# GpSimd's check of unit 1 moved behind the three chunks of unit 0

**Profiler page.** How to read it: one execution, slowest core, us unless ns; L and a number is a source line. 1 busy time by engine, 2 the same in 40 slices (tenths; PEclk the granted TensorE clock), 3 DMA queues, 4 the chain that set the end, 5 groups by cost and what they waited for, 6 DMA issues and landing times.

```text
span 1085.1 us, 16152 instructions
## 1 busy us (share of the span) xinstructions
PE 953.3 (88%) x6304; PEld 864.8 (80%) x6304; DVE 641.9 (59%) x1084; ACT 558.7 (51%) x893; POOL 36.8 (3%) x76
## 2 busy tenths in 40 slices
PE   0046559969999989999999999999999999999998
PEld 0035558869889989899999999888888888888886
DVE  6835476668677786777874457544534434444443
ACT  8425474664686667867664367532434233242332
POOL 0120010010100101001010000000000000000000
PEclk9996698989999999999999999999999999999999
DMA  7462072081370823707135035200101010010000
GB/s 259 141 126 72 6 87 97 19 150 59 52 161 19 147 70 49 167 20 116 56 47 84 1 110 162 65 1 1 59 1 59 1 33 25 1 59 1 30 1 30
DMA packets 35681, 71.67 MB, mean 66 GB/s; under 512 B 4208, under 2 KB 20720, under 8 KB 35568
## 3 DMA queue, kind: packets, MB, share of 16 engines
q1 hardware_dynamic: 32304, 60.90, 21.7%
q0 software_dynamic: 3264, 9.44, 6.4%
HBM read 42.01 MB, written 9.44 MB: 47 GB/s over the span
## 4 chain that ended last, share of the span: by engine, by line
PE 72%; DMA 10%; DVE 7%; issue 5%; ACT 4%; POOL 1%; SPq 0%; ACTq 0%; DVEq 0%; POOLq 0%
PE hps L1054 10%; PE acc L1074 10%; PE hps L1056 10%; PE hps L1055 10%; PE acc L1076 10%; PE acc L1075 10%; DMA kT<-kq 8%; PE aps L1005 5%; PE aps L1034 4%; PE aps L1027 2%; POOL kT L563 1%; PE aps L1009 1%; ACT L590 1%; DMA kT<-t_d 1%; DMA stage<-w_in_dram 1%
## 5 line engine op out<-in xcount | busy, mean ns | idle before, releaser
L898 DVE SCALAR_TENSOR_TENSOR sp<-hps,sp 128x384 f32<-128x384 f32 (+1 forms) x224 | 136.3, 608 | 60.8 <-ACT sp L684 51.7
L691 ACT ACTIVATE sp<-hps 128x512 f32<-128x512 f32 x96 | 57.5, 599 | 222.4 <-PE hps L1056 222.4
L909 DVE TENSOR_SCALAR gh<-sp 128x512 fp32r<-128x512 f32 x96 | 41.0, 427 | 202.1 <-PE acc L1076 202.1
L1005 PE MATMUL aps<-qT,kT 96*128 96x128 f32 x384 | 59.9, 309 | 98.7 <-DMA kT<-kq 89.1
L1005 PEld LDWEIGHTS aps<-qT,kT 96*128 96x128 f32 x384 | 56.9, 221 | 101.6 <-issue 90.9
L1074 PE MATMUL acc<-gh,wb_h 128*128 128x384 f32 x384 | 134.5, 350 | 3.1 <-DVE gl L912 2.3
L1076 PE MATMUL acc<-gh,wb_l 128*128 128x384 f32 x384 | 128.8, 336 | 0.0
L1075 PE MATMUL acc<-gl,wb_h 128*128 128x384 f32 x384 | 128.7, 335 | 0.0
L1074 PE MATMUL acc<-gh,wa_h 128*128 128x512 f32 x288 | 112.0, 389 | 0.0
L1075 PE MATMUL acc<-gl,wa_h 128*128 128x512 f32 x288 | 112.0, 389 | 0.0
L1076 PE MATMUL acc<-gh,wa_l 128*128 128x512 f32 x288 | 112.0, 389 | 0.0
(11 more groups left out here) (131 smaller groups left out, 2026.2 us busy)
## 6 DMA issues: line engine op xcount, KB each, us to landing
stage<-w_in_dram SPq DMA_DIRECT2D x16, 384.0 KB, 4.0
stage<-w_out_dram SPq DMA_DIRECT2D x16, 384.0 KB, 3.4
vs<-v_in_dram SPq DMA_DIRECT2D x24, 224.0 KB, 2.9
qq<-qT_in_dram SPq DMA_DIRECT2D x8, 576.0 KB, 4.0
kq<-kT_in_dram SPq DMA_DIRECT2D x8, 576.0 KB, 5.2
y<-y_sb SPq DMA_DIRECT2D x24, 192.0 KB, 7.0
x_in<-y SPq DMA_DIRECT2D x6, 768.0 KB, 5.5
out_dram<-y_sb SPq DMA_DIRECT2D x18, 256.0 KB, 2.3
```

The source lines that it names most:

```text
L898: V.scalar_tensor_tensor(whole, hps[g % 3][:, 0:width(u)], 0.0, whole, ALU.max, ALU.add).then_inc(g_sum, 1)
L1005: last = MM(ps[:, h * P:(h + 1) * P], kT[0:D2, i * HG + h, at_time(c)], qT[0:D2, i * HG + h, at_time(c)], start=True, stop=True)
```

**Old kernel.**

- time, median of 3 runs: 1087.39 us (1083.75 to 1088.04)
- profiled execution: time, span: 1087.18 us, 1085.1 us
- granted TensorE clock, mean: 0.968
- TensorE busy: 953.3 us (88%)
- VectorE busy: 641.9 us (59%)
- ScalarE busy: 558.7 us (51%)
- GpSimd busy: 36.8 us (3%)
- the chain that ended last: PE 72%, DMA 10%, DVE 7%, issue 5%, ACT 4%, POOL 1%

**Computes.**

```python
def _attn_ref(q, k, v, a_re, a_im):
    mag = np.sqrt(a_re * a_re + a_im * a_im)
    scale = np.minimum(mag, 0.999) / (mag + 1e-06)
    a_re_n, a_im_n = (a_re * scale, a_im * scale)
    ...
    for t in range(S):
        ar, ai = (a_re_n[:, :, t, :, None], a_im_n[:, :, t, :, None])
        new_re = ar * S_re - ai * S_im
        new_im = ar * S_im + ai * S_re
        kv = np.einsum('bhd,bhe->bhde', k[:, :, t], v[:, :, t])
        S_re, S_im = (new_re + kv, new_im)
        y[:, :, t] = np.einsum('bhd,bhde->bhe', q[:, :, t], S_re)
...
def _moe_ref(x, w_in, w_out):
    h = x @ w_in
    g = np.maximum(h, 0.0) + np.log1p(np.exp(-np.abs(h)))
    return g @ w_out
...
def _moe2_ref(x, w_in, w_out):
    h = x @ w_in
    g = np.where(h > 0.0, h, np.exp(np.minimum(h, 0.0)) - 1.0)
    return g @ w_out
```

**Modification.** GpSimd's instruction stream has `check(CH)`, the check of pass 3 (unit 1), behind the three `general` of unit 0 instead of ahead of them. Nothing else differs.

```diff
@@ -570,9 +570,9 @@
             for part in PARTS[2:]:
                 for n in range(CH):
                     turn_k(n, part)
-            check(CH)
             for c in range(CH):
                 chain = general(c, chain)
+            check(CH)
             for what, *args in queue_times():
                 if what == "check":
                     check(args[0] + CH - 1)
```

**Outcome.** The edit saved 0.89% of the run time.

| | before | after |
|---|---|---|
| time, median | 1087.38 us (1083.75 to 1088.04, 6 runs) | 1077.59 us (1075.69 to 1078.97, 6 runs) |
| ratio, 95% interval | | 0.9911 (0.9893 to 0.9929) |
| profiled execution: time, span | 1087.18 us, 1085.1 us | 1078.97 us, 1076.9 us |

The medians are 9.8 us apart. TensorE's waits from 40 us on (engine line, releaser: us in total, times, longest) are, in the kernel before,

The account below looks back on a forecast made before the run. The ramp was taken as bound by GpSimd's late signal, then by ScalarE's softplus and unit 1 preparation. Softplus gains 8.65 + 0.90 = 9.5 us, so 1087.4 - 9.5 = 1077.9; predicted 1078 us, range 1074 to 1083.

Parts of the forecast that it names:

- the idle 16.7 us were a wait for `x_final`: Before the first `hidden` matmul at 120.38 us: TensorE's 16.68 us of idleness wait for GpSimd's `x_final`, held behind `check(3)`.
- `x_final` would come with unit 0's last chunk: GpSimd, unit 0: moved up, the three `general` find flags set; `x_final` comes with chunk 2, `hidden(0)` starts near 104 us.
- 16.5 us sooner for TensorE would count for only 9.5: ScalarE: `exp_up` holds the first softplus to about 115.0 us, 8.65 sooner; the second saves another 0.90; 9.5 us together.
- the gain would arrive whole: Turned k and all that follows move up 9.5 us; otherwise waits for units 1 to 3 take it back, ending near 1087.
- the three `general` fill the 5.7 us: GpSimd, from the reduction's end at 114.70 us to 120.38: three `general` of unit 0 take about 1.9 us each.
- a slower clock after TensorE's new gap: TensorE, after the new gap at 112 to 117 us: a slower clock could cost 1 to 2 us of the gain.

**Why the prediction was right, and which of its sizes was not.**

The cause is shown: at the first `hidden` TensorE waited last for `x_final`, the signal that no chunk of unit 0 has to be redone, and GpSimd gave it only after it had waited for unit 1's preparation, whose end on VectorE is the mark `bad`. The change puts that wait behind the signal. With TensorE's wait for that signal taken out and GpSimd's order left as it was, the kernel took 1074.6 us against 1088.25 us of the kernel before on the same chip, and the first softplus started 0.79 us after unit 1's `bad`, as with the change (0.80 us; before it, 9.58 us). The change itself brought 9.8 us (1087.38 to 1077.59 us).

- That the idle 16.7 us were a wait for `x_final`: right. The trace names no releaser, because GpSimd's `general`, the block that reads a chunk's flag and raises `x_final`, leaves no rows when nothing is redone; the reading came from the program and from what ended just before. That `x_final` would come with unit 0's last chunk was too late by over 20 us, which cost nothing, as `x_lo` comes with that chunk in any case.
- That 16.5 us sooner for TensorE would count for only 9.5: right, and it is the step that made the number. ScalarE's `exp_up`, a piece of unit 1's preparation, stands ahead of the first softplus and waits for VectorE in either order. The first softplus came 8.78 us sooner (8.65 predicted; the rows that it came from, 123.64 and 114.95, give 8.69) and the second 9.79 (9.55 predicted), counted from `bad`. When `exp_up` was put behind the two softplus as well, the transfers that turn k of unit 1 were issued 2.97 us sooner still.
- That the gain would arrive whole: right. Unit 1's k is turned 9.82 us sooner, and from there to the end the two executions took 937.6 and 937.1 us. The transfers took nothing back; they moved along. That the medians differ by just 9.8 us is closer than their interval (7.7 to 11.6 us) can promise.
- That the three `general` fill the 5.7 us between the end of GpSimd's reduction of `bad` and TensorE's start, about 1.9 us each: wrong. With the three replaced by raising their semaphores 0.58 us of it were left, so they took 5.1, and not evenly. It was 0.93 us with one behind the check, 3.23 with two and 5.67 with three: the first is nearly free and each further one takes 2.3 to 2.4 us. This error didn't touch the forecast, as the change takes all three out of the way, but it did spoil that for one `general` behind the check: 1083.5 us expected, 1080.6 measured.
- That a slower clock after TensorE's new gap could cost 1 to 2 us: the gap came and the clock fell, and nothing was lost. The gap was longer than said, 8.61 us where 112 to 117 had been named. At its end (119.15 us) the granted clock was 0.50, the lower level of 1.2 GHz. But it was 0.50 in the kernel before too, when TensorE came out of its gap of 16.68 us, and the stretch of slow matmuls ended near 125 us in both. And TensorE has slack here: at its next wait for an `add` (VectorE's sum behind a softplus), before the seventh `hidden`, it waited 0.17 us where it had waited 1.93 before, so the slow matmuls used up slack only.

That gap in the changed kernel, by stretches of 4 us (columns: length; busy us of PE, PEld, DVE, ACT and POOL, with the number of instructions; granted TensorE clock; DMA share; GB/s). The clock is still 1.00 while TensorE runs ahead, and falls to 0.50 in the gap. The kernel after, then the kernel before from its gap on:

```profile
108.00:112.00 4.00, 2.54 (x15) 2.22 (x13) 3.97 (x5) 0.00 (x0) 0.00 (x0) 1.00 0.74 274
112.00:116.00 4.00, 0.00 (x0) 0.00 (x0) 3.90 (x8) 0.15 (x1) 0.00 (x0) 0.83 0.00 0
116.00:120.00 4.00, 0.85 (x3) 0.85 (x4) 0.81 (x4) 3.87 (x8) 0.38 (x1) 0.50 0.00 0
```

```profile
112.00:116.00 4.00, 0.00 (x0) 0.00 (x0) 2.12 (x6) 1.16 (x1) 0.38 (x1) 0.50 0.00 0
116.00:120.00 4.00, 0.00 (x0) 0.00 (x0) 0.00 (x0) 0.00 (x0) 0.00 (x0) 0.50 0.01 4
120.00:124.00 4.00, 3.62 (x11) 3.65 (x12) 0.00 (x0) 0.36 (x1) 0.00 (x0) 0.50 0.01 2
```

Not tried: whether a larger part of the remaining gap could be filled by moving VectorE's first `add` ahead of unit 1's `bad` too.

**What to carry to other kernels.**

An engine with 3% busy time can still bound a stage: when a short signal stands behind a long wait in one in-order stream, its place in the stream sets the time, and the profile of this kernel showed it only as idle time without a releaser. Before counting such idle time as a gain, look in each consumer's stream for what stands ahead of the first dependent instruction and waits for something else; here that cut 16.5 us to 9.8. Between executions that drift by some microseconds, count from an event that the change can't move.

**What the runs showed of the hardware.**

A conditional block that is jumped over, with the read of its flag ahead of it, isn't free on GpSimd. From the end of the reduction to TensorE's start it was 0.58 us with the semaphores raised alone, 0.93 with one such block, 3.23 with two and 5.67 with three. So the first behind the wait added 0.35 us, and the second and third took 2.30 and 2.44 us, each with one packet of about 8 KB on an instruction queue. The read of the flag is in the first block as well, so it is not what makes the others long. That the first one's code was loaded during the wait is the likely reading, since one packet fewer than there are blocks comes before TensorE's start; it is argued and not shown, as the fetch itself wasn't varied. The Trainium skill, "Runtime: NRT & Kernel Launch", section "Instruction fetch mechanics", says that a taken branch whose target lies outside the pages at hand forces a fetch before execution goes on. The trace agrees as far as it goes: there is one packet per `general`, but no row shows the engine waiting for it. It also says that blocks are 16 KiB; the packets here are of 8 KB on this queue, one at a time and 2.4 us apart, and the measurement decides.

Between the seven profiled executions (of seven kernels) the start of `bad` near 114 us varied by 4.3 us (111.78 to 116.12). Part of such a spread is there when the first turned k of unit 0 reaches TensorE (65.5 to 68.0 us); where it comes from stays open.
